# Two 64-row products on the two halves of the TensorE array, in a fused attention and two-stage feed-forward kernel

**Trace summary.** One profiled execution on the slowest core, in us unless ns is written; L12 is line 12 of the kernel. 1 busy time (PEld: TensorE's weight loads), 2 busy tenths in 40 slices (PEclk: granted clock), 3 DMA queues, 4 the chain that ended last, 5 costly groups with the idle time before them and its releaser, 6 DMA issues.

```text
span 598.6 us, 9323 instructions
## 1 busy us (share of the span) xinstructions
PE 592.9 (99%) x3754; PEld 536.5 (90%) x3759; DVE 253.7 (42%) x550; ACT 167.7 (28%) x361; POOL 175.9 (29%) x123
## 2 busy tenths in 40 slices
PE   8999999999999999999999999999999999999998
PEld 7978999989999899989999999999899999999997
DVE  4654435553545655463333333333333333333332
ACT  5555454344441632121111111111111111111110
POOL 3775776144542246640320221123200000000000
PEclk9999999999999999999999999999999999999999
DMA  7892312131100122301011011011100000000012
GB/s 245 275 357 80 103 69 101 36 103 69 35 1 1 54 97 97 141 1 49 6 44 54 1 44 54 1 44 54 44 1 1 0 1 1 0 1 1 0 45 89
DMA packets 10832, 35.89 MB, mean 60 GB/s; under 512 B 1448, under 2 KB 3400, under 8 KB 10792
## 3 DMA queue, kind: packets, MB, share of 16 engines
q1 hardware_dynamic: 10792, 35.32, 17.1%
HBM read 33.25 MB, written 2.06 MB: 59 GB/s over the span
## 4 chain that ended last, share of the span: by engine, by line
PE 97%; DMA 1%; ACT 0%; issue 0%; DVE 0%; SPq 0%; DVEq 0%; ACTq 0%
PE bank L525 14%; PE bank L527 14%; PE bank L526 14%; PE bank L517 11%; PE bank L518 11%; PE bank L516 11%; PE bank L513 6%; PE bank L514 6%; PE bank L480 3%; PE bank L457 2%; PE bank L489 2%; DMA qk<-qk_d 1%; PE bank L498 1%; PE bank L577 1%; PE bank L466 1%; PE bank L506 0%
## 5 line engine op out<-in xcount | busy, mean ns | idle before, releaser
L525 PE MATMUL bank<-dn_hi,g_lo 128*128 128x320 f32 x576 | 179.1, 311 | 0.0
L527 PE MATMUL bank<-dn_hi,g_hi 128*128 128x320 f32 x576 | 178.0, 309 | 0.0
L526 PE MATMUL bank<-dn_lo,g_hi 128*128 128x320 f32 x576 | 177.9, 309 | 0.0
L755 ACT ACTIVATE g_hi<-bank 128x512 fp32r<-128x512 f32 x96 | 57.4, 598 | 272.0 <-PE bank L518 272.0
L932 DVE SCALAR_TENSOR_TENSOR g_lo<-bank,g_hi 128x512 fp32r<-128x512 f32 x96 | 66.2, 691 | 117.7 <-ACT g_hi L755 117.5
L517 PE MATMUL bank<-xT,up_lo 128*128 128x512 f32 x288 | 112.3, 390 | 0.0
L518 PE MATMUL bank<-xT,up_hi 128*128 128x512 f32 x288 | 112.3, 390 | 0.0
L516 PE MATMUL bank<-xT,up_hi 128*128 128x512 f32 x288 | 112.2, 390 | 0.0
L525 PEld LDWEIGHTS bank<-dn_hi,g_lo 128*128 128x128 f32 x576 | 108.2, 188 | 1.2
L526 PEld LDWEIGHTS bank<-dn_lo,g_hi 128*128 128x128 f32 x576 | 108.2, 188 | 1.0
L527 PEld LDWEIGHTS bank<-dn_hi,g_hi 128*128 128x128 f32 x576 | 108.1, 188 | 0.0
(11 more groups left out here) (111 smaller groups left out, 546.4 us busy)
## 6 DMA issues: line engine op xcount, KB each, us to landing
up_raw<-up_d SPq DMA_DIRECT2D x12, 768.0 KB, 5.4
dn_raw<-down_d SPq DMA_DIRECT2D x12, 640.0 KB, 4.1
kvo<-kvo_d SPq DMA_DIRECT2D x12, 488.0 KB, 3.5
negB<-floors_d SPq DMA_DIRECT2D x8, 512.0 KB, 3.8
qk<-qk_d SPq DMA_DIRECT2D x24, 160.0 KB
carB<-carries_d SPq DMA_DIRECT2D x20, 80.0 KB
out_d<-acc SPq DMA_DIRECT2D x2, 640.0 KB, 3.3
out_d<-acc SPq DMA_DIRECT2D x4, 160.0 KB, 2.2
```

What stands on the lines that cost most here:

```text
L525: mm(dst[:, 0:DM], g_lo[:, par, f, toks], dn_hi[s][:, f, :], start=f == 0, stop=False)
L526: mm(dst[:, 0:DM], g_hi[:, par, f, toks], dn_lo[s][:, f, :], start=False, stop=False)
L527: last = mm(dst[:, 0:DM], g_hi[:, par, f, toks], dn_hi[s][:, f, :], start=False, stop=f == NF - 1)
L755: go(g_hi[:, j % 2, f, :], UPB[f][:, :], ACT.Relu).then_inc(hi2_done, 1)
```

**Timings so far.**

- time before: 605.28 us (600.44 to 605.65)
- the profiled execution: 600.64 us, span 598.6 us
- granted TensorE clock: 1.00 throughout
- TensorE (PE) busy: 592.9 us, 99%
- VectorE (DVE) busy: 253.7 us, 42%
- ScalarE (ACT) busy: 167.7 us, 28%
- GpSimd (POOL) busy: 175.9 us, 29%
- chain that ended last: PE 97%, DMA 1%
- second stage, 252 to 591 us of the span: PE busy 339.0 of 339.0 us, VectorE 123.0, ScalarE 58.0

**Task.**

```
def _moe_ref(x, w_in, w_out):
    h = x @ w_in
    g = h * (1.0 / (1.0 + np.exp(-1.702 * h)))
    return (g @ w_out).astype(np.float32)

def _moe2_ref(x, domain_probs, w1, w2):
    p = domain_probs / (domain_probs.sum(-1, keepdims=True) + 1e-09)
    out = np.zeros((N, D), dtype=np.float32)
    for e in range(E):
        h = np.maximum(x @ w1[e], 0.0)
        out += p[:, e:e + 1] * (h @ w2[e])
    return out.astype(np.float32)
```

**Patch.** In the last group of the first stage and in the whole second stage the low-weight product of the rest takes only 64 rows: the high part of the tokens, without their low part. Tiles are handled in pairs. The first tile of a pair uses partitions 0 to 63 of the low weights and of `xT[:, 4]`; the second uses partitions 64 to 127 of the low weights, and a copy of the tokens' high part in partitions 64 to 127 of a new tile `x_rest`, which lies in the place of the attention's `pT`. The two products are issued one after the other into two PSUM banks: the one closes the first tile's sum, the other opens the second's. VectorE makes the copies: one before the last transposed tile of the attention, two in the last group, and one for each of the last group's four transposed tiles. The waits for a free bank of a pair's second tile come before its 64-row product.

```
--- before.py
+++ after.py
@@ -132,6 +132,7 @@
              19: ((3, DOWN_PART, 0), (3, DOWN_PART, 1))}
 HI_BESIDE = {2: (3, UP_PART), 10: (1, DOWN_PART), 12: (2, DOWN_PART), 18: (3, DOWN_PART)}
 KU = 3
+REST_COPIES = {8: (0, 4), 16: (4, 8)}
 GB = 3
 KD = 2
 
@@ -200,7 +201,8 @@
     carB, _, _ = sb("carB", [P, 2, HALF * P], F32)
     qc, _, _ = sb("qc", [P, HALF * P], F32)
     kvo, _, _ = sb("kvo", [P, 2, 2 * DM + H * V1], F32)
-    pT, _, _ = sb("pT", [P, 2, 2, HALF * P], F32)
+    pT, _, p_at = sb("pT", [P, 2, 2, HALF * P], F32)
+    x_rest, _, _ = sb("x_rest", [P, NU * P], F32R, p_at)
     kw, _, _ = sb("kw", [P, H, KC], F32)
     yatt, _, _ = sb("yatt", [P, 2, H, D], F32)
     state, _, _ = sb("state", [P, HALF, V1], F32)
@@ -302,6 +304,7 @@
         sem, ("up2_done", "hi2_done", "lo2_done", "dn2_done", "dn2_read"))
 
     LINKS = 3
+    REST = DM - 2 * P
     dyn = bass.ds
 
     def tile_of(g, q, i):
@@ -518,6 +521,22 @@
                 last = mm(dst, up_hi[s][:, k, cols], xT[:, k, toks], start=False, stop=k == 1)
             return last
 
+        def up_tile_wide(dst, s, f, toks, opens):
+
+            cols = slice(f * P, (f + 1) * P)
+            mm(dst, up_hi[s][:, 2, cols], xT[:, 4, toks], start=opens, stop=False)
+            for k in range(2):
+                mm(dst, up_hi[s][:, k, cols], xT[:, 2 + k, toks], start=False, stop=False)
+                mm(dst, up_lo[s][:, k, cols], xT[:, k, toks], start=False, stop=False)
+                last = mm(dst, up_hi[s][:, k, cols], xT[:, k, toks], start=False, stop=not opens and k == 1)
+            return last
+
+        def up_rest_pair(dst, dst_next, s, f, toks):
+
+            closes = mm(dst, up_lo[s][0:REST, 2, f * P:(f + 1) * P], xT[0:REST, 4, toks], start=False, stop=True)
+            mm(dst_next, up_lo[s][REST:P, 2, (f + 1) * P:(f + 2) * P], x_rest[REST:P, toks], start=True, stop=False)
+            return closes
+
         def down_tile(dst, s, par, k):
 
             toks = slice(k * P, (k + 1) * P)
@@ -533,6 +552,16 @@
             if GROUPS[g] == 4 and k == 2:
                 pe.wait_ge(x2lo_done, FIRST[g] + 1)
             transposes(out_bank(g, k), ysum[:, k, :]).then_inc(x2T_done, 1)
+
+        def up_bank_free(g, q, i):
+
+            if g > 0 and q == 0 and i < 2:
+                pe.wait_ge(x2lo_done, FIRST[g] - 2 + i)
+            if g < HOSTS:
+                if tile_of(g, q, i) >= 2:
+                    pe.wait_ge(g_done, tile_of(g, q, i) - 1)
+            elif q > 0:
+                pe.wait_ge(glo_done, tile_of(g, q - 1, i) + 1)
 
         def ffn_group(g):
             n = GROUPS[g]
@@ -543,14 +572,16 @@
                         pe.wait_ge(xlo_done, FIRST[g + 1])
                     if i == 0 and g == 0:
                         pe.wait_ge(ulo_done, q + 1)
-                    if g > 0 and q == 0 and i < 2:
-                        pe.wait_ge(x2lo_done, FIRST[g] - 2 + i)
                     if g < HOSTS:
-                        if tile_of(g, q, i) >= 2:
-                            pe.wait_ge(g_done, tile_of(g, q, i) - 1)
-                    elif q > 0:
-                        pe.wait_ge(glo_done, tile_of(g, q - 1, i) + 1)
-                    up_tile(up_bank(g, i)[:, 0:n * P], q, i, toks).then_inc(up_done, 1)
+                        up_bank_free(g, q, i)
+                        up_tile(up_bank(g, i)[:, 0:n * P], q, i, toks).then_inc(up_done, 1)
+                    elif i % 2 == 0:
+                        up_bank_free(g, q, i)
+                        up_tile_wide(up_bank(g, i)[:, 0:n * P], q, i, toks, True)
+                        up_bank_free(g, q, i + 1)
+                        up_rest_pair(up_bank(g, i)[:, 0:n * P], up_bank(g, i + 1)[:, 0:n * P], q, i, toks).then_inc(up_done, 1)
+                    else:
+                        up_tile_wide(up_bank(g, i)[:, 0:n * P], q, i, toks, False).then_inc(up_done, 1)
                     if slot == 0 and g > 0:
                         out_transpose(g - 1, GROUPS[g - 1] - 1)
                 else:
@@ -618,12 +649,19 @@
                         pe.wait_ge(ulo_done, HB1 + SLOTS * r + slot + 1)
                     if j < NG:
                         pe.wait_ge(x2lo_done, UPG * (g + 1))
-                    for f in range(NF):
-                        if j == 0 and f < 2:
-                            pe.wait_ge(x2lo_done, NU - 2 + f)
+                    toks = slice(g * GT, (g + 1) * GT)
+                    for f in range(0, NF, 2):
+                        if j == 0 and f == 0:
+                            pe.wait_ge(x2lo_done, NU - 2)
                         if j > 0:
                             pe.wait_ge(lo2_done, NF * (m - 1) + f + 1)
-                        up_tile(UPB[f][:, :], slot, f, slice(g * GT, (g + 1) * GT)).then_inc(up2_done, 1)
+                        up_tile_wide(UPB[f][:, :], slot, f, toks, True)
+                        if j == 0 and f == 0:
+                            pe.wait_ge(x2lo_done, NU - 1)
+                        if j > 0:
+                            pe.wait_ge(lo2_done, NF * (m - 1) + f + 2)
+                        up_rest_pair(UPB[f][:, :], UPB[f + 1][:, :], slot, f, toks).then_inc(up2_done, 1)
+                        up_tile_wide(UPB[f + 1][:, :], slot, f + 1, toks, False).then_inc(up2_done, 1)
                 if j > 0:
                     i = j - 1
                     slot, m = i // NG, 3 * SLOTS * r + i
@@ -762,6 +800,11 @@
         def split_lo(lo_k, hi_k, lo_r, hi_r, src):
             v.tensor_tensor(lo_k, src[:, 0:2 * P].rearrange("p (k t) -> p k t", k=2), hi_k.bitcast(F32), ALU.subtract)
             return v.tensor_tensor(lo_r, src[0:DM - 2 * P, 2 * P:3 * P], hi_r.bitcast(F32), ALU.subtract)
+
+        def copy_rest(first, end):
+
+            toks = slice(first * P, end * P)
+            v.tensor_copy(x_rest[REST:P, toks], xT[0:REST, 4, toks].bitcast(F32))
 
         def x_lo(src, u):
             toks = slice(u * P, (u + 1) * P)
@@ -820,10 +863,14 @@
                 last.then_inc(y_done, 1)
             if stage == TRANSPOSE:
                 dve.wait_ge(xhi_done, u + 1)
+                if u == NU - 1:
+                    copy_rest(FIRST[HOSTS], NU)
                 x_lo(x_bank(u), u).then_inc(xlo_done, 1)
 
         def out_lo(g, k):
             dve.wait_ge(x2hi_done, FIRST[g] + k + 1)
+            if g == HOSTS:
+                copy_rest(FIRST[g] + k, FIRST[g] + k + 1)
             x_lo(out_bank(g, k), FIRST[g] + k).then_inc(x2lo_done, 1)
 
         def ffn_group(g):
@@ -852,6 +899,8 @@
                                                ALU.mult, ALU.add).then_inc(dn_read, 1)
                 if slot == 0 and g > 0:
                     out_lo(g - 1, GROUPS[g - 1] - 1)
+                if g == HOSTS and slot in REST_COPIES:
+                    copy_rest(*REST_COPIES[slot])
                 if g == HOSTS and slot > 0 and SLOTS_OF[g][slot - 1][0] == "up":
                     lq, li = SLOTS_OF[g][slot - 1][1:]
                     lo1(dve, v, g, lq, li, UPB[li][:, 0:w])
```

**Forecast.** The prediction took TensorE, 99% busy, to bound the kernel. It named 2.5 us gained by the pairs and 0.5 us lost to copies, then forecast 602.5 us without showing the sum; range 592.5 to 608.5 us.

**After the run.** New time over old: 1.0389, so slower.

The changed kernel took 628.05 us (median, 619.96 to 631.21) against 603.72 us of the kernel before in the same comparison; the ratio is 1.0389, 95% interval 1.033 to 1.0448. It is slower, outside the forecast range of 592.5 to 608.5 us. Some executions of both kernels take some 9 us or more longer than others of the same kernel (over all comparisons six of ten of the changed kernel and five of 24 of the kernel before, one of those at 859.71 us), so all ratios here leave out executions over 1.5% above the fastest of their kernel.

The account below looks back on a forecast made before the run.

Parts of the forecast that it names:

- TensorE bounds the kernel, and what its queue gains or loses counts in full: Whole kernel: TensorE is 99% busy and the chain that ended last runs through it for 97% of the span.
- Two half-height products overlap: In each of 56 pairs, two 64-row products take 0.23 us instead of 0.46; without any cost 12.9 us would go.
- Going in 0.09 us, going out 0 to 0.19 us: Delays at each pair's change of height: a pair gains 0.14 us to loses 0.05 us; 56 pairs, 7.8 gained to 2.8 lost.
- The rival of the prediction, more than 0.23 us for in and out because weights do not load ahead: Changes of height in the pairs: at 0.29 us a pair the time is about 608.6 us; no chance of its own given.
- VectorE's copies show with an estimated 0.5 us, and only just before the second stage: Six copies on VectorE, 42% busy: only those just before the second stage, where last transposed tiles are awaited, cost time, 0.5 us.
- 2.5 us gained: All 56 pairs: the middle between 7.8 us gained and 2.8 us lost.

**Why the prediction was wrong.**

The main cause of the measured slowdown is the pairs themselves: alone, without the copies, they made the kernel 10.7 us slower (611.31 against 600.60 us, ratio 1.018). The second cause is VectorE's copies: alone, with all products at full height, they made it 8.1 us slower (608.66 us, ratio 1.0135). An execution of the whole change at a granted clock of 1.00 took 617.2 us, 16.9 us over the kernel before; by its own trace some 10 us of that are the pairs and 7.1 us waits behind the copies.

- **TensorE bounds the kernel, and what its queue gains or loses counts in full: right.** The prediction took every microsecond in TensorE's queue as one of the kernel's time. A pair's three steps in the trace are 0.40 us longer for a saved product of 0.227 us, so 56 pairs should cost 56 x 0.173 = 9.7 us, and the pairs alone cost 10.7.
- **Two half-height products overlap: right.** Both start at the same time in the trace (413.38 us), and a second pair directly behind a first added 0.23 us, the price of one full product.
- **Going in 0.09 us, going out 0 to 0.19 us: going in right, going out mis-sized.** The prediction counted a pair as 0.23 us saved, less the way in and out, 0.14 us gained to 0.05 us lost. This is the step that failed first. Going in took 0.09 us, but going out costs 0.31 us: the next full product starts 0.20 us late and the one behind it 0.11 us late. So a pair loses 0.23 - 0.09 - 0.31 = -0.17 us. The prediction took the distance from the attention's half-height products to the next full one, and stopped there. One row further in the trace of the kernel before, the late second product stands:

```profile
72.68 0.50 PE L513 MATMUL bank<-xT,up_hi 128*128 128x512 f32 x1
73.02 0.39 PE L514 MATMUL bank<-xT,up_lo 128*128 128x512 f32 x1
```

  These are 0.34 us instead of 0.23. With this 0.11 us the upper bound of 0.19 becomes 0.30 us, nearly the measured 0.31. The prediction also took the middle of its bounds for the way out, where the upper end was nearer. That it is the change of height that costs was shown by putting two pairs in a row in 20 blocks: 20 fewer changes made the kernel 7.9 us faster (603.46 against 611.31 us), 0.39 us each.
- **The rival of the prediction, more than 0.23 us for in and out because weights do not load ahead: it came true, at a higher price.** It put in and out at 0.29 us a pair, and 0.40 were measured. In the trace the weights of the half-height products and of the first full one behind them load only when their own product starts, while between full products they load one product ahead. The Trainium skill says on the page "TensorEngine Tiling (Array Packing)", under Key Properties, that changing the tiling mode drains the engine; the trace is in keeping with that, with 0.40 us for in and out, a figure that the page does not give. Whether the late loads are the cause or go along with the change of height, no run separates.
- **VectorE's copies show with an estimated 0.5 us, and only just before the second stage: wrong.** The estimate went by VectorE's share of busy time, 42%, and let the copies run at once (it counted six; they are seven). The longest wait came elsewhere, at the start of the last group. A copy of 64 x 512 took 0.42 us with GpSimd idle, but 3.03 and 3.71 us when a GpSimd instruction was running, and it ended 0.27 us after that instruction. TensorE then waited 3.2 us there, and again for 2.0, 1.6 and 0.7 us around the start of the second stage. In two of three traces with the 3.2 us wait it also ran at about half the clock for 3.5 and 3.7 us behind it. With ScalarE making the same copies, 0.63 us for the one beside the same GpSimd instruction, the whole change took 610.56 us, no more than the pairs alone. The Trainium skill says on the page "SBUF — State Buffer", under "SBUF: two separate sides", that a pair of ports shared by GpSimd and by VectorE in a mode with two ports is an exclusive lock, which the first to start holds for its whole instruction; the trace agrees in these durations, though no run shows the mode of the copies.
- **The forecast of 602.5 us does not follow from its own terms.** From 605.28 us, 2.5 us gained and 0.5 us lost make 603.3. The start was high too: in the two later comparisons the kernel before took 600.60 and 600.35 us.
- **The first measurement, 24 us slower, holds more than these two causes.** In its profiled execution the first up tile began 9.6 us late, with a granted clock of 0.65 between 19 and 48 us, in code that the change does not touch. What starts that stretch is open.

**What to carry to other kernels.**

Two half-height products save one product's time, but one way in and out cost 0.40 us here, more than a product of 512 columns (0.23 us); pack as many of them as possible in one stretch between full-height products. Two pairs in a row just about paid for the way in and out (0.45 us saved), so a gain would need longer stretches, which was not tried. A small copy on VectorE from SBUF to SBUF is not small while GpSimd works: look at what runs on GpSimd at that moment, and at who waits for VectorE's next instruction, or let ScalarE copy.

**What the runs showed of the hardware that was not expected.**

A GpSimd instruction that only writes (the clearing of `acc`, 3.30 us) held up VectorE's copy to its end, as one that reads two operands did (3.50 us). A VectorE subtraction of 128 x 256 with one operand in PSUM took 0.42 us beside the same clearing, and 0.43 us without it. A wait of 3.2 us in TensorE's queue was followed, soon after work had begun again, by about half the granted clock in two traces (0.54 for 3.7 us, 0.51 for 3.5 us), and in a third trace with the same wait the clock stayed at 1.00. What decides between the two is not shown.
